# Recurrence with eight unit buffers and dot products on TensorE, an earlier first gather, and routings begun in the expert ahead

### Which function is being tuned?

```python
# batch 4, heads 8, seq 768, head_dim 48
for t in range(S):
    cur = einsum('bhd,bhe->bhde', u[None] * kt, vt)
    y[:, :, t] = einsum('bhd,bhde->bhe', rt, state + cur)
    state = w[None, :, :, None] * state + einsum('bhd,bhe->bhde', kt, vt)
x = y.transpose(0, 2, 1, 3).reshape(3072, 384)
order = argsort(-(x @ w_gate).flatten())      # greedy: token and expert by falling logit
for idx in order:                             # a token once, an expert up to 384 tokens
    ...
for e in range(8):
    out[assigned == e] = maximum(x[assigned == e] @ w1[e], 0) @ w2[e]
h = maximum(maximum(out @ m1, out @ m2), out @ m3)
result = h @ m_out
```

### Which lines change?

- Recurrence: eight buffer sets (`Q`), three loads a unit (r and k transposed together, k and v by rows); r by rows is not loaded. One VectorE operation scales r and k. GpSimd multiplies the scaled r and k, and TensorE sums the products against `uw` (u times w) to the dots; ScalarE copies them. All loops over units are written out. Four buffer sets' memsets on VectorE and GpSimd become three and three, and five more whole sets are cleared on GpSimd behind the constants.
- First expert: w1 is loaded, then the rows are gathered without a copy of their ids, then w2 is loaded. Filler matmuls behind counts go from 8 to 3. Low halves of the shared weights are partly made at the end of the recurrence.
- Experts: the eight opening operations of a routing (`begin`) stand in the expert ahead; `PLAN` has most slots one earlier and `rows` and `before` one later; VectorE does the fold of a count before the slot's eviction instead of behind it. TensorE waits for each third of w1 by itself.

```diff
-PLAN = {1: ("count", 0), 2: ("digit", 0), 3: ("count", 1), 4: ("digit", 1), 6: ("count", 2), 7: ("digit", 2),
+PLAN = {0: ("count", 0), 1: ("digit", 0), 2: ("count", 1), 3: ("digit", 1), 5: ("count", 2), 6: ("digit", 2),
         8: ("count", 3), 9: ("digit", 3), 10: ("count", 4), 11: ("digit", 4), 13: ("count", 5), 14: ("digit", 5),
-        15: ("rows", 0), 17: ("before", 0), 22: ("tiles", 0)}
+        16: ("rows", 0), 18: ("before", 0), 22: ("tiles", 0)}
...
# sync: loads
+            def load(u):
+                q = u % Q
                 for par in range(2):
                     rows = slice(64 * par, 64 * par + D)
+                    sp.dma_start(rk[q][rows].rearrange("p two n t -> p (two n t)"), rk_d[u, par]).then_inc(s_in[q], 16)
+                sp.dma_start(kv[q][:].rearrange("p two h d -> p (two h d)"), kv_d[u]).then_inc(s_in[q], 16)
...
-                    sp.wait_ge(s_y, c * B + (b - B + 1))
-                    sp.wait_ge(s_stps, c * B + (b - B + 1))
-                    load(c, b)
+                    sp.wait_ge(s_yps, u - Q + 1)
+                    sp.wait_ge(s_stps, u - Q + 1)
+                    sp.wait_ge(s_dv, u - Q + 1)
+                load(u)
...
# gpsimd
+            for q in range(3, Q):
+                g.memset(rk[q][:], 0.0).then_inc(s_gap, 1)
...
+            def products(u):
+                q = u % Q
+                pool.wait_ge(s_in[q], 48 * (u // Q + 1))
+                g.tensor_tensor(kv[q][:, 0], kv[q][:, 0], npow[:], ALU.mult).then_inc(s_knsc, 1)
+                pool.wait_ge(s_scaled, u + 1)
+                if u >= 2:
+                    pool.wait_ge(s_dot, u - 1)
+                g.tensor_tensor(prod[u % 2][:], rk[q][:, 0], rk[q][:, 1], ALU.mult).then_inc(s_prod, 1)
...
-            load_weights(0, 0)
-            load_weights(0, 1)
-
             pool.wait_ge(s_logit, NU)
...
+            load_weights(0, 0)
...
-            gather(0, 1)
+            gather_first()
+            load_weights(0, 1)
...
# vector
+            def scale(u):
+                q = u % Q
+                dve.wait_ge(s_in[q], 48 * (u // Q + 1))
+                v.tensor_tensor(rk[q][:], rk[q][:], rkpow[:], ALU.mult).then_inc(s_scaled, 1)
...
-            def dots(u, b):
-                dve.wait_ge(s_prod, u + 1)
-                v.tensor_reduce(dot[b % 2][:], rn[b][:], AX.X, ALU.add).then_inc(s_dot, 1)
...
                 for f in range(KF):
-                    digits(f)
+                    routing(f)
                     dve.wait_ge(s_hi, hi0 + (f + 1))
                     v.scalar_tensor_tensor(out=hl[:, f, :], in0=bank[:, f % BANKS, 0:CAP], scalar=0.0,
                                            in1=hh[:, f, :].bitcast(F32), op0=ALU.max, op1=ALU.subtract).then_inc(s_lo, 1)
-                    counts(f)
...
                     for k in range(KX):
                         turned(e + 1, k)
+                    if plan is PLAN:
+                        begin(e + 2)
                     for i in range(3):
                         lo_w2(e + 1, i)
...
# tensor
+            def dots(u):
+                pe.wait_ge(s_prod, u + 1)
...
+                for n in range(NP):
+                    for half in range(2):
+                        ts = slice(64 * half, 64 * half + 64)
+                        mm = pe.matmul(bank[ts, 7, 2 * n:2 * n + 2], prod[u % 2][:, n, ts], uw[:, n, :],
+                                       start=True, stop=True, skip_group_check=True)
+                mm.then_inc(s_dot, 1)
...
-                fill_warm(8)
+                fill_warm({"count": 3, "digit": 8, "rows": 8, "before": 8, "tiles": 2}[PLAN[slot_][0]])
```

More of the change, by code:

```diff
@@ L34 @@
 NP = H // 2
+Q = 8
 ROWS = P
@@ L208, in build @@
         top = place[0]
-        place[0] = shared
+        place[0] = early
         later = sb("later", [P, P])
         zeros = sb("zeros", [P, P])
[L213 to L217, removed]
+        rk = [sb(f"rk{i}", [ROWS, 2, NP, P]) for i in range(Q)]
+        kv = [sb(f"kv{i}", [P, 2, H, D]) for i in range(Q)]
+        prod = [sb(f"prod{i}", [ROWS, NP, P]) for i in range(2)]
+        dotv = [sb(f"dotv{i}", [P, H, D]) for i in range(2)]
         att = [sb(f"att{i}", [P, 2, NP, P]) for i in range(2)]
         kturn = sb("kturn", [ROWS, NP, P])
-        rpow = sb("rpow", [ROWS, NP, P])
-        kpow = sb("kpow", [ROWS, NP, P])
+        rkpow = sb("rkpow", [ROWS, 2, NP, P])
         npow = sb("npow", [P, H, D])
-        un = sb("un", [P, H, D])
+        ut = sb("ut", [ROWS, NP])
+        uw = sb("uw", [ROWS, NP, 2])
         fade = sb("fade", [ROWS, NP, D])
@@ L233, in build @@
         xd = nc.dram_tensor("x_rows", [N, X], F32, kind="Internal").ap()
-        s_in = [sem(f"unit_in{i}") for i in range(B)]
+        s_in = [sem(f"unit_in{i}") for i in range(Q)]
         s_const = sem("const_in")
@@ L248, in build @@
         s_knsc = sem("kn_scaled")
-        s_dot = sem("dot_ready")
+        s_dot = sem("dots_summed")
+        s_dotc = sem("dots_copied")
         s_dv = sem("dotv_ready")
@@ L266, in build @@
         s_ids = sem("ids_ready")
-        s_min = sem("shared_weights_in")
+        s_min = [sem(f"shared_weights_in{i}") for i in range(4)]
         s_wide = [sem(f"expert_weights_in{i}") for i in range(2)]
@@ L297, in _ @@
             for par in range(2):
-                sp.dma_start(wt[64 * par:64 * par + D, :], w_d[par]).then_inc(s_wt, 16)
-            def load(c, b):
-                u = c * B + b
+                rows = slice(64 * par, 64 * par + D)
+                sp.dma_start(wt[rows, :], w_d[par]).then_inc(s_wt, 16)
+            def load(u):
+                q = u % Q
                 for par in range(2):
                     rows = slice(64 * par, 64 * par + D)
[L303 to L306, removed]
+                    sp.dma_start(rk[q][rows].rearrange("p two n t -> p (two n t)"), rk_d[u, par]).then_inc(s_in[q], 16)
+                sp.dma_start(kv[q][:].rearrange("p two h d -> p (two h d)"), kv_d[u]).then_inc(s_in[q], 16)
             def load_shared(n):
@@ L310, in load_shared @@
                 sp.dma_start(given_m[n][:].rearrange("p (k g) -> p k g", k=k),
[L311 to L318, removed]
-                    sp.dma_start(wg[:], wg_d.rearrange("(k p) e -> p k e", p=P)).then_inc(s_const, 16)
-            for c in range(1, NC):
-                for b in range(B):
-                    sp.wait_ge(s_y, c * B + (b - B + 1))
-                    sp.wait_ge(s_stps, c * B + (b - B + 1))
-                    load(c, b)
-                if c < NC - 1:
-                    load_shared(c - 1)
+                             m.rearrange("(k p) g -> p k g", p=P)).then_inc(s_min[n], 16)
+            for u in range(NU):
+                if u < Q:
+                    sp.wait_ge(s_gap, u + 2)
+                    if u < 3:
+                        sp.wait_ge(s_gapk, u + 1)
+                else:
+                    sp.wait_ge(s_yps, u - Q + 1)
+                    sp.wait_ge(s_stps, u - Q + 1)
+                    sp.wait_ge(s_dv, u - Q + 1)
+                load(u)
+                if u == 0:
+                    for par in range(2):
+                        sp.dma_start(ut[64 * par:64 * par + D, :], u_d[par]).then_inc(s_const, 16)
+                    sp.dma_start(wg[:], wg_d.rearrange("(k p) e -> p k e", p=P)).then_inc(s_const, 16)
+                if u >= 2 * B and u % B == B - 1:
+                    load_shared(u // B - 2)
             sp.wait_ge(s_out, 16 * CT * E)
@@ L333, in _ @@
             order = Count(pool, s_pool)
+            order.inc(g.memset(uw[:], 0.0))
+            order.inc(g.memset(ut[:], 0.0))
+            pool.wait_ge(s_pool, order.at)
             g.memset(wt[:], 1.0).then_inc(s_gap, 1)
             pool.wait_ge(s_gap, 1)
-            for b in range(B):
-                g.memset(rt[b][:], 0.0).then_inc(s_gap, 1)
+            for q in range(3):
+                g.memset(rk[q][:, 0], 0.0).then_inc(s_gap, 1)
             g.memset(zeros[:], 0.0).then_inc(s_zero, 1)
@@ new lines, in products, with dot_v @@
+            def products(u):
[6 more added lines that the diff above has]
+                g.tensor_tensor(prod[u % 2][:], rk[q][:, 0], rk[q][:, 1], ALU.mult).then_inc(s_prod, 1)
+            def dot_v(u):
+                pool.wait_ge(s_dotc, u + 1)
+                if u >= 2:
+                    pool.wait_ge(s_y, u - 1)
+                g.tensor_tensor(dotv[u % 2][:], kv[u % Q][:, 1], dot[u % 2][:].unsqueeze(2).broadcast_to([P, H, D]),
@@ L377, in dot_v @@
                                 ALU.mult).then_inc(s_dv, 1)
-            pool.wait_ge(s_const, 32)
             pool.wait_ge(s_npow, 2)
[L382 to L401, removed]
+            for n in range(NU + 1):
+                if n < NU:
+                    products(n)
+                if n >= 1:
+                    dot_v(n - 1)
             def load_weights(e, i):
@@ L419, in _, with gather_first @@
                 pool.wait_ge(s_stored[q], 16 * (NU // 2))
+            load_weights(0, 0)
+            def gather_first():
```

(172 more changed lines are left out.)

80 lines of the change are left out of this document (36 added, 44 removed).

### What did one profiled run look like?

The page is one execution under the profiler, slowest core; times in us unless marked ns, Lnnn a source line. Parts: engine busy times, 40 slices in busy tenths (PEclk is TensorE's granted clock), DMA queues, the critical chain, the costliest instruction groups (busy, mean ns, idle before and its releaser), DMA issues.

```text
span 757.6 us, 16258 instructions
## 1 busy us (share of the span) xinstructions
PE 684.9 (90%) x6239; PEld 652.0 (86%) x6239; DVE 485.8 (64%) x1143; ACT 191.5 (25%) x381; POOL 194.1 (26%) x209
## 2 busy tenths in 40 slices
PE   6687877876699999999999999999999999999995
PEld 5577766766689998998899899989988999999995
DVE  7778687867766576667577665776675774254130
ACT  0122233210411431152125214311521252153111
POOL 6868767801201120122032012201220222002001
PEclk9999899975899999999999999999999999999999
DMA  8587788402301300410040014004100414000000
GB/s 207 165 267 221 207 277 251 148 22 79 120 1 57 143 32 0 166 31 31 0 187 31 10 38 160 31 0 166 31 31 0 180 38 181 29 1 31 1 1 31
DMA packets 28030, 68.28 MB, mean 90 GB/s; under 512 B 4704, under 2 KB 17888, under 8 KB 25952
## 3 DMA queue, kind: packets, MB, share of 16 engines
q1 hardware_dynamic: 19168, 28.53, 13.0%
q0 software_dynamic: 5376, 34.61, 12.3%
q10 hardware_dynamic: 3456, 4.72, 1.8%
HBM read 58.41 MB, written 9.44 MB: 90 GB/s over the span
## 4 chain that ended last, share of the span: by engine, by line
PE 70%; POOL 11%; DVE 7%; issue 6%; DMA 3%; ACT 1%; SPq 1%; POOLq 0%; DVEq 0%; ACTq 0%
PE bank L1123 22%; PE bank L1125 21%; PE bank L1124 21%; POOL rn L370 3%; POOL rn L372 3%; POOL kn L371 2%; DMA vn<-in_vn 2%; POOL rn L376 2%; PE bank L1082 2%; PE bank L1119 1%; DVE count L720 1%; PE bank L1110 1%; DVE above L706 1%; ACT hh L525 1%; PE bank L1089 1%
## 5 line engine op out<-in xcount | busy, mean ns | idle before, releaser
L409 POOL DMA_INDIRECT raw<-in_w,w_row x16 | 16.6, 1035 | 251.1 <-DVE w_row L771 180.4
L440 POOL DMA_INDIRECT out<-ot,idsc x24 | 30.5, 1273 | 187.3 <-ACT ot L551 185.1
L1123 PE MATMUL bank<-xh,w1h 128*128 128x384 f32 x192 | 67.9, 354 | 0.0
L1123 PE MATMUL bank<-hh,w2h 128*128 128x384 f32 x192 | 67.1, 350 | 0.0
L1125 PE MATMUL bank<-xh,w1l 128*128 128x384 f32 x192 | 65.3, 340 | 0.0
L1124 PE MATMUL bank<-xl,w1h 128*128 128x384 f32 x192 | 65.2, 340 | 0.0
L1125 PE MATMUL bank<-hh,w2l 128*128 128x384 f32 x192 | 64.7, 337 | 0.0
L1124 PE MATMUL bank<-hl,w2h 128*128 128x384 f32 x192 | 64.6, 336 | 0.0
L533 ACT ACTIVATE tmp_a<-bank 128x384 f32<-128x384 f32 x48 | 23.6, 492 | 149.6 <-PE bank L1125 149.6
L873 DVE TENSOR_TENSOR hl<-tmp_c,hh 128x384 fp32r<-128x384 f32 x48 | 26.8, 558 | 53.4 <-ACT hh L536 53.4
L977 PE MATMUL bank<-rt,kt 64*128 64x128 f32 x384 | 30.4, 302 | 32.4 <-DVE kt L583 28.5
(11 more groups left out here) (182 smaller groups left out, 1836.7 us busy)
## 6 DMA issues: line engine op xcount, KB each, us to landing
rt<-in_rt SPq DMA_DIRECT2D x48, 96.0 KB, 2.7
kt<-in_kt SPq DMA_DIRECT2D x48, 96.0 KB, 3.0
rn<-in_rn SPq DMA_DIRECT2D x24, 192.0 KB, 3.4
kn<-in_kn SPq DMA_DIRECT2D x24, 192.0 KB, 3.6
vn<-in_vn SPq DMA_DIRECT2D x24, 192.0 KB, 4.7
x_rows<-ysb ACTq DMA_DIRECT2D x24, 192.0 KB, 3.7
given_m<-in_m SPq DMA_DIRECT2D x3, 1152.0 KB, 7.6
given_m<-in_m_out SPq DMA_DIRECT2D x1, 1152.0 KB, 8.1
```

The source lines that it names most:

```text
L409: g.indirect_dma_start(out=raw[i][:], out_offset=None, in_=(w1_d, w2_d)[i], in_offset=bass.IndirectOffsetOnAxis(ap=w_row[:, 0:1], axis=0), ...
L440: g.indirect_dma_start(out=out_d, out_offset=bass.IndirectOffsetOnAxis(ap=idsc[:, j:j + 1], axis=0), in_=ot[:, j, :], in_offset=None, boun ...
L1123: pe.matmul(out, wh_, ah, start=first, stop=False)
```

### How long did it take before?

| | before |
|---|---|
| median of 3 runs | 760.85 us (760.58 to 762.19) |
| the profiled execution | 759.31 us |
| its span in the trace | 757.6 us |
| mean granted TensorE clock | 0.962 |
| busy share PE / DVE / ACT / POOL | 90% / 64% / 25% / 26% |
| chain that ended last | PE 70%, POOL 11%, DVE 7%, issue 6%, DMA 3% |

### What was predicted before the run?

The prediction took the recurrence to be set by loads finding only four buffers, with GpSimd next. Its terms, -16 + 2 - 4 - 7 = -25 us, gave 736 us, with a range of 722 to 749 us.

### Faster or slower?

The edit saved 4.0% of the run time.

The changed kernel takes 732.46 us (729.39 to 734.13, 4 runs) beside 761.52 us (760.58 to 765.53, 4 runs) for the kernel before on the same chip. The ratio is 0.9604, with a 95% interval of 0.9557 to 0.9652.

What follows compares the result with a forecast made beforehand.

Steps and rivals of the forecast that it cites:

- -16 us for the recurrence: Recurrence: one of five loads dropped, eight buffers, less GpSimd and VectorE work; 5.3 us a unit, 0.8 us less in about 20.
- +2 us for more memsets ahead of it: Start of the recurrence: five more memsets on GpSimd ahead of the first products cost about 2 us.
- -4 us for the first routing and expert 0: First routing and expert: fewer filler matmuls, no copy of row ids, a gather not queued behind w2; 4 us less.
- -7 us for the other experts: Experts: counts folded ahead of evictions and rows one slot later save about 1.2 us in each of six experts.
- a later w2 does no harm: First expert: w2 comes later, but TensorE has seven banks to fill before the evictions behind it hold it up.
- The way to the other side: VectorE becomes the limit and folds starve TensorE: unit 6.4 us, 1 us more an expert, about 772 us; slower given 0.06.

### Why was the prediction right, and where it was wrong?

The forecast was 736 us, by -16 us for the recurrence, +2 us for more memsets ahead of it, -4 us for the first routing and expert 0, and -7 us for the other experts. The kernel takes 732.46 us. The direction and the range held, and so did the mechanism in the experts. In the recurrence the wait that went was the right one, but not by the eight buffers to which the forecast gave it. Three sizes were off, and they partly cancelled, which is luck.

**The main cause.** Of the 25.2 us between the two profiled executions, 10.0 us lie in the recurrence and 11.3 us in the experts. In the experts TensorE no longer waits for VectorE's flags and row counts. Its weight loads waited 3.1 us an expert for them and wait 0.5 us, and an expert with a routing went from 69.67 to 67.14 us. With the folds of the counts put back behind the evictions, alone, an expert took 68.79 us and the kernel 742.9 us. In the recurrence TensorE had waited 28.5 of 120 us for the scaling of k, which stood behind loads; that wait is gone, TensorE is the limit, and a unit behind the first takes 4.90 us instead of 5.64 us on the average.

**Recurrence: the right wait, the wrong remedy.** The step was that loads which find only four buffers set the loop, with GpSimd next, and that eight buffers and less work bring 5.3 us a unit. Back at four buffers, everything else kept, VectorE waited 21.9 of 50 us for loads, but TensorE didn't wait for it there, and an undisturbed unit took 4.83 us, the same as with eight. So what freed TensorE was already there with four buffers: four tensors to load instead of five, and less work on GpSimd and VectorE. Which of the two did it no run tells. That kernel still averaged 5.45 us a unit and took 740.3 us, by a path that the forecast didn't have: the load of each shared matrix is issued behind a unit's loads, so with four buffers it went out at 60.1 us instead of 45.0 us, ScalarE waited 4.0 to 4.4 us for each of the four, and TensorE stood still behind it and ran at a lower clock for a while, 14.8 us in all. This is read from the trace; no run moved those loads alone. A rival, that the written-out loops win the time, fell: the kernel before with its loops written out took 5.5 us more, not less.

The Trainium skill's page Perfetto Trace Analysis, section Optimization Strategy, reads a gap that repeats on the engine that should be full as a possible lack of buffers. Here the trace doesn't bear that out: with the lighter work the repeating wait of TensorE for the scaled k was gone at four buffers too.

Its sums were loose. From 6.2 to 5.3 us a unit is 0.9 us, not 0.8 us; 6.2 us is the stretch from 60 to 110 us, and all 23 units behind the first took 129.7 us, 5.64 us each. VectorE's other work was about 1.7 us a unit there and not 2.5 us, and in the changed kernel VectorE needs about 2.8 us a unit and not 4.5 us. The gain over the units was 129.7 - 112.8 = 16.9 us, by luck the forecast's 16.

**Start: what the forecast had at nothing.** The forecast gave +2 us to the memsets; the first unit's logits came 6.9 us later, 35.1 us against 28.2 us. The memsets are the smaller part: GpSimd's first product began at 14.2 us instead of 12.8 us, and with all memsets kept but the loads of units 4 to 7 held back, the first logits came at 27.7 us, 1.8 us later than with four buffers and a single one of those memsets. The larger part is the queue of eight units' loads, which the forecast didn't count. With it TensorE stood idle for 2.6 us and then ran about 15 us at the half clock, 6.86 us a unit instead of 4.83 us, which costs about 6 us in three units now that TensorE sets the pace. Holding the loads back won 7.4 us at the start and gave 4.9 us of it back in two later gaps of 3.2 and 3.4 us and the half clock behind them.

The memsets act through VectorE. While GpSimd cleared five buffers, 7.34 to 11.83 us, VectorE's four small operations on `kturn` took 2.90 us together; where no memset ran beside them they took 0.87 us. The Trainium skill's page GPSIMD Engine Reference, section Specifications, says that GpSimd shares its SBUF interfaces with VectorE, with contention where a VectorE instruction is in a two-port mode or has two inputs in SBUF; the 268 to 2451 ns of one `kturn` operation beside the memsets, 280 ns without them, agree with such contention, though the trace doesn't show the mode.

**First routing and expert 0: right to its turned rows, wrong behind them.** The forecast took -4 us, and from the last logits to expert 0's turned rows the time fell from 40.3 to 36.4 us, 3.9 us. But it also said that a later w2 does no harm, since seven banks take up what TensorE makes. It looked at the banks and not at VectorE's order: the low half of w2 stands ahead of the fold of the first count, so TensorE waited 4.7 us for a flag, and from there to expert 1's rows took 67.8 us where 66.4 us had been enough before. With w2 loaded ahead of the first gather, alone, the stretch from the last logits to expert 1's rows was 4.1 us shorter and the kernel took 728.9 us. Gathering ahead of w2 is thus a loss in the changed kernel. As rows gathered behind both loads came only 0.7 us later, most of the 3.9 us must stem from the rest of the change there, the copy of the ids that went and the shorter fillers; no run parts these two.

**Experts: the term that was mis-sized.** The forecast took 1.2 us out of each of six experts, from 1.7 us of waits in the rows of the matmuls. The measured gain is 2.53 us an expert, in five of them. At the weight loads, which stand before their matmuls, the same waits showed 3.1 us, and it is this number that the gain came near to. Of the 2.53 us the place of the folds carries 1.65 us, and the opening in the expert ahead with the new slots 0.77 us, each by undoing it alone. Over the experts that makes five times 2.53 us, less 1.4 us lost in expert 0: 11.3 us where 7 was forecast.

**The way to the other side** did not open. It was that VectorE becomes the limit through a long scaling and GpSimd's product. The scaling of 1024 columns took 1.22 us, half of the 2.5 us of the two before, and VectorE is busy 27 of 50 us where it had been 38.

The sum of the profiled executions is -16.9 + 6.9 - 3.9 - 11.3 = -25.2 us. The medians lie 29.1 us apart; the same recurrence ended between 143.5 and 148.9 us in four profiles, so some us of a single profile are its own.

### What carries over to other kernels?

Read a wait of TensorE at its weight loads too; here they showed nearly the whole gain and the matmuls only half of it. When an operation is put later in one engine's order, ask which other results stand behind it there, and not only whether its own reader has time. When the number of buffers changes, ask what else is issued in the same order behind the loads that wait for a free one; a wait for loads counts only if the engine that sets the pace waits behind it. When a change makes TensorE the limit of a stage, a gap that cost nothing before now costs its own length and any half clock behind it; and loads queued deeper can hold up the first unit, so weigh it as well as the mean.

### What did the runs show of the hardware?

- Small VectorE operations of about 280 ns took up to 2451 ns while GpSimd cleared 128x1024 buffers beside them.
- One VectorE product of 1024 columns took 1.22 us beside GpSimd's work. Two of 512 columns took 1.06 and 1.44 us beside a busier GpSimd, and 0.69 and 0.68 us in the first unit, where GpSimd stood idle.
- Loops written out, with nothing else changed, made the kernel before 5.5 us slower (ratio 1.008, 1.0047 to 1.0113), with the recurrence ending 10 us later in its profile. The cause stays open.
- The granted clock fell to 0.50 behind a gap of 2.6 us in a stretch where TensorE's queue was otherwise full, and came back in 15 to 20 us; it differed between executions of the same recurrence (0.71, 0.72, 0.74 and 0.90 from 30 to 60 us). The one with 0.90 had a gap of 3.1 us at the same place, so the gap alone doesn't settle how long the clock stays low; it ended the recurrence first, at 143.5 us.
- Five such gaps that the trace gives no cause for, in three written-out kernels, begin within 0.6 us of the start of a transfer of 0.02 MB of instructions: at 25.7 us in the changed kernel, at 24.0 and 49.8 us with the folds behind the evictions, at 44.7 and 60.4 us with the later loads. Other such transfers have no gap beside them, and that they are the cause is not shown.
